# VectorE's order in a slice with transposed y: the parts of x first, then the mask, the low part of g and the gate pass

## What was changed

In VectorE's `step`, the call that makes the two parts of x (`rest_x`) moves from behind the scaling of the hidden values to the head of the slice, ahead of the mask (`mask_scores`), the low part of g (`rest_next`) and the scaling (`scale_hidden`). It acts in the slices that have transposed y; the others keep their order. The instructions, their operands and waits stay the same.

```diff
             def step(j, f, now=None, taken=None, passed=None, slot=None):
+                if passed:
+                    rest_x(*passed)
                 if now:
                     mask_scores(*now)
                 if slot:
                     rest_next(*slot)
                 if f % 2:
                     scale_hidden(j, f)
-                if passed:
-                    rest_x(*passed)
                 if now:
                     last = (now[0], now[1] - 1) if now[1] else (now[0] - 1, UNITS - 1)
                     if keeps_state(*last):
```

## The program it belongs to

```python
def _attn_ref(r, k, v, w, u):            # 4 batches, 8 heads, 768 steps, 48 channels
    for t in range(S):
        kt, vt, rt = (k[:, :, t], v[:, :, t], r[:, :, t])
        cur = np.einsum('bhd,bhe->bhde', u[None] * kt, vt)
        y[:, :, t] = np.einsum('bhd,bhde->bhe', rt, state + cur)
        state = w[None, :, :, None] * state + np.einsum('bhd,bhe->bhde', kt, vt)
def _moe_ref(x, w_in, w_out):            # 384 -> 2048 -> 384
    h = x @ w_in
    sp = np.where(h > 20.0, h, np.log1p(np.exp(np.minimum(h, 20.0))))
    return (h * np.tanh(sp)) @ w_out
def _moe2_ref(x, w_in, w_out):
    h = np.maximum(x @ w_in, 0.0)
    return h * h @ w_out
def reference(...):
    attn_out = _attn_ref(r, k, v, w, u)
    x = attn_out.transpose(0, 2, 1, 3).reshape(B * S, H * D)
    return _moe2_ref(_moe_ref(x, ...), ...)
```

## Where the time went without the edit

| | |
|---|---|
| time, median of 3 runs | 984.35 us (983.6 to 984.97) |
| time of the profiled execution | 984.53 us |
| its span in the trace | 982.8 us |
| mean granted TensorE clock | 0.982 |
| TensorE matmul busy | 948.3 us, 96% |
| VectorE busy | 575.6 us, 59% |
| ScalarE busy | 494.8 us, 50% |
| GpSimd busy | 177.5 us, 18% |
| chain that ended last | PE 84%, DVE 6%, issue 3%, ACT 3%, DMA 3% |

### Profiler output for the unedited kernel

The page is one execution under the profiler, slowest core; times in us unless marked ns, Lnnn a source line. Parts: engine busy times, 40 slices in busy tenths (PEclk is TensorE's granted clock), DMA queues, the critical chain, the costliest instruction groups (busy, mean ns, idle before and its releaser), DMA issues.

```text
span 982.8 us, 13473 instructions
## 1 busy us (share of the span) xinstructions
PE 948.3 (96%) x4634; PEld 797.9 (81%) x4634; DVE 575.6 (59%) x966; ACT 494.8 (50%) x717; POOL 177.5 (18%) x136
## 2 busy tenths in 40 slices
PE   6779999999999999999999999999999999999998
PEld 5767888888888888888887788888888888888887
DVE  7848877777777777767745665434434334343332
ACT  1246666666566666666667883333333333333332
POOL 6444521122211112221100553000000000000000
PEclk9669999999999999999999999999999999999999
DMA  8422122211111111122030220000000000000000
GB/s 310 168 109 92 60 73 83 78 61 59 59 59 59 59 59 59 59 75 91 12 113 1 81 65 1 1 13 19 0 32 0 0 32 0 26 6 0 33 1 32
DMA packets 9822, 52.48 MB, mean 53 GB/s; under 512 B 1216, under 2 KB 1344, under 8 KB 6720
## 3 DMA queue, kind: packets, MB, share of 16 engines
q1 hardware_dynamic: 9792, 52.11, 14.6%
HBM read 47.38 MB, written 4.72 MB: 53 GB/s over the span
## 4 chain that ended last, share of the span: by engine, by line
PE 84%; DVE 6%; issue 3%; ACT 3%; DMA 3%; SPq 1%; DVEq 0%; ACTq 0%
PE acc L1034 25%; PE h L1021 13%; PE h L1023 12%; PE h L1022 12%; PE acc L1038 12%; PE a_ps L976 3%; DMA x_sb<-weights 2%; PE b_ps L1003 2%; PE y_ps L1003 1%; PE a_ps L981 1%; ACT L539 1%; DVE g_sb L792 1%; DVE hidden L808 1%; PE b_ps L998 1%; ACT hidden L521 1%
## 5 line engine op out<-in xcount | busy, mean ns | idle before, releaser
L1034 PE MATMUL acc<-g_sb,w_sb 128*128 128x512 f32 x1152 | 303.2, 398 | 3.5 <-DVE x_sb L856 3.5
L506 ACT ACTIVATE g_sb<-hidden 128x512 fp32r<-128x512 f32 x192 | 121.3, 632 | 280.8 <-PE acc L1038 253.1
L1034 PEld LDWEIGHTS acc<-g_sb,w_sb 128*128 128x128 f32 x1152 | 210.2, 189 | 46.7 <-DVE x_sb L856 4.3
L1021 PE MATMUL h<-x_sb,w_sb 128*128 (+1 forms) x576 | 233.3, 405 | 4.3 <-DVE x_sb L751 3.2
L1023 PE MATMUL h<-x_sb,w_sb 128*128 (+1 forms) x576 | 225.8, 392 | 0.0
L1022 PE MATMUL h<-x_sb,w_sb 128*128 (+1 forms) x576 | 225.4, 391 | 0.0
L792 DVE TENSOR_TENSOR g_sb<-hidden,g_sb 128x512 fp32r<-128x512 f32 x192 | 140.2, 730 | 117.2 <-ACT g_sb L506 116.7
L1038 PE MATMUL acc<-g_sb,w_sb 128*128 128x512 f32 x576 | 163.2, 391 | 0.0
L826 DVE SCALAR_TENSOR_TENSOR hidden<-h,hidden 128x512 f32<-128x512 f32 x96 | 66.4, 692 | 117.9 <-ACT hidden L558 117.6
L1021 PEld LDWEIGHTS h<-x_sb,w_sb 128*128 128x128 f32 x576 | 109.2, 190 | 26.1 <-issue 3.6
L1023 PEld LDWEIGHTS h<-x_sb,w_sb 128*128 128x128 f32 x576 | 108.6, 189 | 23.6
(11 more groups left out here) (116 smaller groups left out, 828.3 us busy)
## 6 DMA issues: line engine op xcount, KB each, us to landing
ring<-loads SPq DMA_DIRECT2D x22, 1408.0 KB, 5.9
x_sb<-weights SPq DMA_DIRECT2D x16, 384.0 KB, 5.2
ring<-weights SPq DMA_DIRECT2D x16, 384.0 KB, 3.1
out<-x_sb SPq DMA_DIRECT2D x5, 768.0 KB, 3.3
hidden<-loads SPq DMA_DIRECT2D x1, 1024.0 KB, 9.4
x_sb<-loads SPq DMA_DIRECT2D x1, 1024.0 KB, 11.8
x_sb<-loads SPq DMA_DIRECT2D x2, 384.0 KB, 11.2
out<-ring SPq DMA_DIRECT2D x3, 256.0 KB, 2.1
```

The costliest lines, as they stand in the source:

```text
L506: nc.scalar.activation(g_sb[:, par, 0, :], q_sb[:, par, :], ACT.Copy).then_inc(g_round, 1)
L1021: nc.tensor.matmul(h_ps[i][:, :], wt[0], xs[0], start=k == 0, stop=False)
L1034: nc.tensor.matmul(acc[c][:, :], w_sb[:, part, f, DM + c * P:DM + (c + 1) * P], g_sb[:, i, 0, :], start=f == 0 and part == 0, stop=False)
```

## Forecast, written ahead of the run

TensorE was taken to bound the kernel where the change acts, so only its waits on VectorE could move the end: 984.35 - 3.2 + 0.8 = 981.95 us, predicted as 982.0 us, range 980.8 to 983.8.

## On the chip

The edit hardly moved the run time (-0.46%).

The changed kernel takes 979.43 us (median; 979.11 to 981.15), the kernel before, run beside it, 984.08 us (983.47 to 984.97). The ratio is 0.9954, 95% interval 0.9943 to 0.9965: 0.46% faster, 3.4 to 5.6 us. The profiled execution took 979.31 us, its span is 977.6 us and its mean granted clock 1.0.

A forecast was written before the change was run, and what follows sets the result against it.

The forecast's parts named there:

- The main cause: Slice before a tile boundary: five times the next tile's first up-projection waits for low x; parts made earlier remove all five.
- the price of the five waits: Slice before a tile boundary: TensorE's five waits for low x, taken as 3.2 us in all, so minus 3.2 us.
- The price behind the copy-outs: Slice following a tile's copy-out: the later mask makes TensorE wait about 0.2 us at four boundaries, plus 0.8 us.
- The base: Whole kernel before the change: 984.35 us, from which the forecast subtracted 3.2 us and to which it added 0.8 us.
- The strongest way to a slower kernel: All 20 slices: late scaling delays ScalarE and gates, next mask stalls TensorE 0.3 us each; adds 6 us; slower 0.05.

## Review

### Why the prediction was wrong

**The main cause was named rightly.** It was forecast that five times, in the slice ahead of a tile boundary, TensorE's first up-projection waits for the low part of x, and that making it at the head of the slice takes all five waits away. All five went (3.2 us of idle time in the row before, none after). With the new order in that slice alone the kernel kept the whole gain (ratio 0.9955 against 0.9954), and with it in the other three slices alone it gained nothing (1.0005). The five waits are the main cause of the measured gain: 4.2 us gross by the times at which the same instruction starts in the two traces, and 3.8 us net of what the later mask gives back. In the trace with the new order in the slice ahead of the boundary alone 4.22 us were won and nothing was given back; with the new order in the other three slices alone 0.40 us were lost.

**The step that failed is the price of the five waits: 4.2 us, not 3.2 us.** The prediction took the idle time printed in the row of waits. In an unbroken stream a matmul of 512 columns lasts 0.39 us but the next begins 0.23 us after it, so 0.16 us of every matmul is hidden under its successor. A wait exposes that too: at the boundary at 332 us the first up-projection, when nothing holds it, starts 0.17 us before the end of the group ahead of it. Measured from start to start, this boundary cost 0.76 us where the row said 0.60, and 0.83 by VectorE's additions of y on either side of it. The others cost 0.81, 0.79, 0.76 and, at the last, 1.01 us: there the row said 0.73, and behind the wait the second matmul came 0.11 us later after the first than in the undisturbed stream. The Trainium skill says the same in "TensorE: Matmul & The Clock Gate", under "Single matmul latency" and "Back-to-back issue gap": by its isolated formulas a full-clock matmul of 512 columns has a latency of 379 ns and a gap of 216 ns, and their difference, an estimate from that page, is 163 ns. The trace agrees (0.39 less 0.23 us).

**The price behind the copy-outs was mis-sized too: 0.4 us, not 0.8 us.** It was forecast that behind a copy-out the later mask would hold TensorE 0.2 us at four boundaries. It did hold it, but for about 0.1 us each time. (In the slice ahead of a boundary the mask was forecast to slip by 1.2 us; it slipped by 0.6, mostly because VectorE had stood 0.48 us waiting for the scores ahead of it. TensorE lost nothing there either way.) With the two terms right the prediction's own sum is 984.35 - 4.2 + 0.4 = 980.55 us, still just outside the stated range, which began at 980.8.

**The sum also left out the clock.** The base, 984.35 us, was taken as if it held waits alone. The trace of before has a stretch behind the last copy-out, about 528 to 532 us, in which TensorE is granted its lower level, 1.2 GHz, after standing 2.07 us; the trace of after stands 2.06 us and keeps 2.4 GHz. That is 1.5 of the 5.2 us between the spans (982.8 - 3.7 - 1.5 = 977.6). Of the 1.1 us between the corrected sum and 979.43 us, 0.3 us is the base itself (984.08 us in six executions, 984.35 in the first three). The remaining 0.8 us could be this clock, but it is not shown that the change bought it. The changed kernel itself, run on another chip, showed the fall and a span of 979.5 us instead of 977.6; 1.6 us of that lie behind the last copy-out, the rest ahead of the first boundary. Its gain there was 2.7 us by the medians and a ratio of 0.9962 (0.9948 to 0.9975). Removing only the last boundary's wait, suspected of bringing the fall on, gave ratios of 0.9986 and 0.9996, where the fall's 1.5 us on top of the wait would have given 0.9976. In eight traces of six kernels the fall cost 1.5 to 1.6 us where it came; it came in two of the three that keep the last boundary's wait and in one of the five that do not. Whether the change makes the fall rarer stays open; what it gives without it is 3.8 us, which lies in the intervals of both comparisons. On this the Trainium skill, in the same page under "What's actually happening", says that the monitor behind the clock gate runs freely, unaligned with the kernel, so that one kernel meets a different transition from run to run. The two traces of the changed kernel, 2.06 us of standing without a fall and 2.07 us with one, agree with that; where the monitor stood in either is not shown.

**The strongest way to a slower kernel did not come.** It supposed that VectorE is late at the head of all 20 slices, and that the scaling, up to 1.2 us later, delays ScalarE, the gates and the next mask. ScalarE did start its arctan later (in slice 12 it now waits 0.97 us for the scaling, 0.36 before) and the gates waited for the sines, but low g and the mask had enough time in hand: with the new order in slices 0, 4 and 8 alone the ratio was 1.0005 (0.9996 to 1.0015), and the lead over the kernel before did not change across slices 4 and 8.

### What to carry to other kernels

Put first, in an engine's order, what another engine needs first, and look for the slice where the need is real: here one slice in sixteen carried the whole gain. Size a wait of TensorE from start to start against an undisturbed repeat of the same pair, since the idle time in a row leaves out the overlap that the wait destroys (about 0.17 us each, a quarter of a 0.6 us wait). And before subtracting from a measured base, look at the granted clock in its trace: here a base with a fall in it and a result without one differ by 1.5 us more than the change gives.

### What the runs showed of the hardware

After a stop of 2.07 us, TensorE's clock fell in some executions and not in others, in the same kernel. Where it fell, it did so only after work had gone on again: matmuls were back at 523.75, the clock was full until 525 and at half until about 528.6, and this stretch took 1.6 us longer than without the fall. In the kernel before, matmuls were back at 527.10 and the clock was full until 528. The rows of matmuls show the two levels too: one of 512 columns took 0.39 us at full and 0.63 us at half. During the head of the kernel, where TensorE was busy for only 40.9 of 61 us, the clock was at 0.77 on the mean of the first 61 us before and at 1.00 after, and yet the tiles began within 0.2 us of each other (y at 58.54 and 58.33 us): a low mean clock says little until one sees where it lay.
